# Attention and two expert layers on one core: the turned scores, the sums and the weight pieces in another order, and an opening on other engines

**Trace summary.** How to read it: one execution, slowest core, us unless ns; L and a number is a source line. 1 busy time by engine, 2 the same in 40 slices (tenths; PEclk the granted TensorE clock), 3 DMA queues, 4 the chain that set the end, 5 groups by cost and what they waited for, 6 DMA issues and landing times.

```text
span 904.9 us, 15455 instructions
## 1 busy us (share of the span) xinstructions
PE 889.4 (98%) x5646; PEld 831.8 (92%) x5646; DVE 507.4 (56%) x1017; ACT 500.9 (55%) x997; POOL 202.5 (22%) x199
## 2 busy tenths in 40 slices
PE   8989999999999999999999999999999999999998
PEld 6878899999999999999999989999899998999997
DVE  4776865535445445331113688576576576576565
ACT  4566645455444545421232788666576566566665
POOL 9652452443424343211543000000000000000000
PEclk9999999999999999999999999999999999999999
DMA  5775423233232332203310600200200200200001
GB/s 137 190 197 137 105 63 93 67 80 73 54 97 57 78 82 55 66 14 96 118 62 14 235 1 1 70 1 1 70 0 0 70 0 0 70 0 0 35 1 36
DMA packets 52005, 57.09 MB, mean 63 GB/s; under 512 B 25201, under 2 KB 35930, under 8 KB 51946
## 3 DMA queue, kind: packets, MB, share of 16 engines
q1 hardware_dynamic: 51658, 56.10, 22.4%
q10 hardware_dynamic: 288, 0.20, 0.1%
HBM read 37.16 MB, written 9.49 MB: 52 GB/s over the span
## 4 chain that ended last, share of the span: by engine, by line
PE 85%; DVE 1%; ACT 1%; issue 0%; POOL 0%; POOLq 0%; DVEq 0%
PE M_ps L725 8%; PE M_ps L727 8%; PE M_ps L726 8%; PE S_ps L818 5%; PE S_ps L817 5%; PE S_ps L816 5%; PE O_ps L790 4%; PE O_ps L788 4%; PE O_ps L789 4%; PE M_ps L790 4%; PE M_ps L788 4%; PE M_ps L789 4%; PE M_ps L735 3%; PE M_ps L737 3%; PE M_ps L736 3%; PE T_ps L817 2%
## 5 line engine op out<-in xcount | busy, mean ns | idle before, releaser
L725 PE MATMUL M_ps<-x,w_h 128*128 128x288 f32 x576 | 171.2, 297 | 0.5 <-DVE m_tmp L917 0.5
L726 PE MATMUL M_ps<-x,w_l 128*128 128x288 f32 x576 | 169.6, 294 | 0.0
L727 PE MATMUL M_ps<-x,w_h 128*128 128x288 f32 x576 | 169.6, 294 | 0.0
L725 PEld LDWEIGHTS M_ps<-x,w_h 128*128 128x128 f32 x576 | 108.1, 188 | 2.3 <-DVE m_tmp L917 0.7
L726 PEld LDWEIGHTS M_ps<-x,w_l 128*128 128x128 f32 x576 | 108.2, 188 | 0.1
L727 PEld LDWEIGHTS M_ps<-x,w_h 128*128 128x128 f32 x576 | 108.1, 188 | 0.0
L1200 ACT ACTIVATE away<-rest 128x384 f32<-128x384 f32 x96 | 50.5, 526 | 98.9 <-DVE rest L995 98.9
L852 DVE TENSOR_REDUCE neg_max<-S_ps 128x1 fp32r<-128x192 f32 (+4 forms) x160 | 71.1, 483 | 59.3 <-PE S_ps L624 59.1
L1306 POOL TENSOR_TENSOR h_l<-h_f,h_h 128x288 fp32r<-128x288 f32 x48 | 39.7, 826 | 224.0 <-ACT h_h L1133 224.0
L917 DVE TENSOR_TENSOR m_tmp<-M_ps,m_tmp 128x288 f32<-128x288 f32 x48 | 21.9, 457 | 118.3 <-PE M_ps L727 118.2
L1105 ACT ACTIVATE pt_h<-T_ps 128x448 fp32r<-128x448 f32 (+1 forms) x88 | 44.2, 502 | 73.1 <-PE T_ps L674 72.6
(11 more groups left out here) (132 smaller groups left out, 2285.0 us busy)
## 6 DMA issues: line engine op xcount, KB each, us to landing
qk_hl<-qk_hm SPq DMA_DIRECT2D x64, 144.0 KB, 2.5
qk_raw<-qT SPq DMA_DIRECT2D x32, 144.0 KB, 2.9
qk_raw<-kT SPq DMA_DIRECT2D x32, 144.0 KB, 3.2
w_raw<-w SPq DMA_DIRECT2D x12, 384.0 KB, 4.6
y_d<-y_out SPq DMA_DIRECT2D x32, 144.0 KB, 1.8
y_raw<-y_d SPq DMA_DIRECT2D x6, 768.0 KB, 4.7
out<-o_out SPq DMA_DIRECT2D x17, 256.0 KB, 2.1
win_raw<-w_in SPq DMA_DIRECT2D x16, 256.0 KB, 6.9
```

The source lines that it names most:

```text
L725: mm(o, w_h, x_h, start=k == 0, stop=False)
L726: mm(o, w_l, x_h, start=False, stop=False)
L727: last = mm(o, w_h, x_l, start=False, stop=k == KM - 1)
```

**Old kernel.**

- median of 3 (lowest, highest): 906.62 us (904.78, 908.18)
- the profiled execution, its span: 906.71 us, 904.9 us
- TensorE matmul busy: 889.4 us, 98%
- VectorE busy: 507.4 us, 56%
- ScalarE busy: 500.9 us, 55%
- GpSimd busy: 202.5 us, 22%
- TensorE's share of the chain that ended last: 85%
- TensorE busy in 0 to 20 us: 16.7 of 20 us
- TensorE busy in 60 to 80 us, granted clock: 16.7 of 20 us, 0.91
- TensorE busy in 100 to 120 us: 18.2 of 20 us

**Computes.**

```python
scores = scale * np.matmul(q, k.transpose(0, 1, 3, 2))        # (4, 8, 576, 576), scale = 1/8
scores = np.where(block_i >= block_j, scores, -1e9)           # blocks of 64 positions
scores = scores - np.max(scores, axis=-1, keepdims=True)
attn = np.exp(scores)
attn = attn / (np.sum(attn, axis=-1, keepdims=True) + 1e-09)
x = heads_joined(np.matmul(attn, v))                          # (2304, 512)
h = np.maximum(np.maximum(x @ w1, x @ w2), x @ w3)            # (2304, 768)
x = h @ w_out                                                 # (2304, 512)
h = x @ w_in                                                  # (2304, 2048)
out = (h * np.cos(h)) @ w_out2                                # (2304, 512)
```

**Change tried.** TensorE's `bare` list has `x2` ahead of `vA`. VectorE's has `sums` ahead of the weight pieces, `inverse` and `norm_low` ahead of `s4`. ScalarE's has `norm_high` ahead of `x3` and `take` ahead of the weight pieces. The weights are split in periods 7 to 13 and not 9 to 13. In the opening GpSimd sets the fill matmuls' operand, k of the first two heads is loaded through ScalarE's queue, ScalarE also rounds head 1, three fill matmuls go, and the memsets of the values' buffers come after the remainders of head 0. The `inv_soon` step of SyncE stands next to where `inv_in` of that head stood.

```diff
--- before.py
+++ after.py
@@ -87,24 +87,25 @@
 
 LAG = {"x1": 1, "x2": 1, "x3": 1, "x4": 1, "vA": 2, "vB": 2, "vC": 2, "vD": 2, "take": 2, "sum": 2, "inv": 3, "inv_out": 3,
        "inv_in": 4, "norm0": 5, "norm1": 4, "norm_high": 4, "norm_low": 4, "split": -1, "load": -1, "load_v": 0, "split_v": 1,
-       "sums": 2, "inverse": 3, "spread": 3, "norm": 3, "high_soon": 3, "low_soon": 3}
+       "sums": 2, "inverse": 3, "spread": 3, "norm": 3, "high_soon": 3, "low_soon": 3, "inv_soon": 3}
 
 
 TURNED = H
 SOON = TURNED - 1
+NEXT = TURNED + 1
 SQUARE = 32
 LAG = {"full": LAG, "bare": LAG}
 PE_PERIOD = {
-    "bare": ["s1", "s0", "x1", "vA", "x2", "s4", "x3", "x4", "vB", "m", "vC", "vD"],
+    "bare": ["s1", "s0", "x1", "x2", "vA", "s4", "x3", "x4", "vB", "m", "vC", "vD"],
     "full": ["vA", "s1", "vB", "s0", "x1", "x2", "vC", "vD", "G1", "x3", "s4", "G3", "x4", "m", "G2"],
 }
 DVE_PERIOD = {
-    "bare": ["s1", "s0", "s4", "inverse", "spread", "norm", "norm_low", "W1", "low_soon", "x1", "x2", "x3", "x4", "W2", "sums"],
+    "bare": ["s1", "s0", "inverse", "norm_low", "s4", "spread", "norm", "low_soon", "sums", "W1", "W2"],
     "full": ["s0", "inv", "norm1", "norm0", "x1", "s1", "norm_low", "G1", "x2", "s4", "x3", "G3", "W1", "G2",
              "x4", "W2"],
 }
 ACT_PERIOD = {
-    "bare": ["x1", "x2", "x3", "norm_high", "x4", "m", "W1", "W2", "take", "high_soon"],
+    "bare": ["x1", "x2", "norm_high", "x3", "x4", "m", "high_soon", "take", "W1", "W2"],
     "full": ["W1", "x1", "x2", "norm_high", "take", "G1", "x3", "split", "G3", "m", "x4", "W2", "G2"],
 }
 POOL_PERIOD = {
@@ -113,7 +114,7 @@
 }
 SP_PERIOD = {
     "bare": ["load", "copy_k", "W1", "copy_q", "W2", "load_v"],
-    "full": ["inv_in", "load", "G1", "sum", "inv_out", "copy_q", "W1", "load_v", "W2", "copy_k", "G3", "m", "G2"],
+    "full": ["inv_in", "load", "G1", "sum", "inv_out", "copy_q", "W1", "load_v", "W2", "copy_k", "G3", "m", "G2", "inv_soon"],
 }
 
 G_SLOTS = [0] * 11 + [5, 5, 5, 6, 5, 5, 5, 5] + [6, 5, 6, 5, 6, 5, 6, 5] + [6, 5, 6, 5, 5, 5, 5, 5, 5]
@@ -136,7 +137,7 @@
 N_WIDE = 6
 LATER = 16
 
-W_SPLIT = {9: (0, 1, 2), 10: (3,), 11: (4, 5, 6, 7, 8, 9), 12: (10, 11, 12, 13, 14, 15, 16),
+W_SPLIT = {7: (0,), 8: (1,), 9: (2, 3), 10: (4, 5), 11: (6, 7, 8, 9, 10), 12: (11, 12, 13, 14, 15, 16),
            13: (17, 18, 19, 20, 21, 22, 23)}
 W_LOADS = {3: (0,), 4: (1,), 5: (2,), 6: (3,), 7: (4,), 8: (5,), 9: (6, 7), 10: (8, 9), 11: (10, 11, 12, 13),
            12: (14, 15, 16, 17)}
@@ -177,10 +178,10 @@
 
 
 
-WARM = 12
+WARM = 9
 FILL = 512
 
-ZEROED = 10
+ZEROED = 4
 
 
 def walk(step, names, weights=()):
@@ -206,7 +207,7 @@
 
 
 
-FIRST_ITEM = {"load": 2, "load_v": 1, "split": 1}
+FIRST_ITEM = {"load": 2, "load_v": 1, "split": 2}
 
 
 def program(nc, qT, kT, v, w1, w2, w3, w_out, w_in, w_out2, ident_in, y_d, out):
@@ -358,6 +359,7 @@
         maxed = {s: sem("maxed_" + s) for s in SCORES}
         m_turned, m_high = sem("m_turned"), sem("m_high")
         marked, rows_set, rows_zero, rows_copied = sem("marked"), sem("rows_set"), sem("rows_zero"), sem("rows_copied")
+        odd_ones, even_ones, v_set = sem("odd_ones"), sem("even_ones"), sem("v_set")
         turned = {s: sem("turned_" + s) for s in STEPS}
         exped = {s: sem("exped_" + s) for s in STEPS}
         pt_low = {s: sem("pt_low_" + s) for s in STEPS}
@@ -525,15 +527,15 @@
                     sum_in(n)
                 elif name == "inv_out" and n % 2 and n >= TURNED:
                     inv_out(n)
-                elif name == "inv_in" and n % 2 and n >= TURNED:
+                elif (name == "inv_in" and n % 2 and n > NEXT) or (name == "inv_soon" and n == NEXT):
                     inv_in(n)
                 elif name == "weights":
                     load_wide(n)
                 elif name == "G" and GROUPS[n][1] == "out":
                     store_y(n)
 
-            load(0)
-            load(1)
+            for n in range(2):
+                sp.dma_start(qk_raw[0:D, n, 0:S], qT[0, n]).then_inc(qk_loaded[n], 16)
             load_v(0)
 
             sp.wait_ge(rows_zero, ZEROED)
@@ -681,7 +683,7 @@
                     if n < N_WHOLE:
                         pe.wait_ge(v_loaded[n // 2 % 2], 48 * (n // 4 + 1))
                         if n == 0:
-                            pe.wait_ge(rows_zero, ZEROED)
+                            pe.wait_ge(v_set, 3)
                     else:
                         pe.wait_ge(v_low, n + 1 - N_WHOLE)
                     if n > 0:
@@ -946,9 +948,6 @@
                 elif name == "weights":
                     split_weights(n)
 
-            V.memset(idle[:, 0:FILL].bitcast(F32), 0.0).then_inc(warm_set, 1)
-
-
             V.memset(k_hm[D:P, 0, :].bitcast(F32), 1.0).then_inc(marked, 1)
             V.memset(q_hm[D:P, 0, :].bitcast(F32), 0.0).then_inc(marked, 1)
             dve.wait_ge(marked, 2)
@@ -963,6 +962,7 @@
                 V.tensor_scalar(rows[D:MARK_END, 0, at:at + MARKS * BLOCK].rearrange("p (b i) -> p b i", b=MARKS),
                                 ident[D:MARK_END, D:MARK_END].unsqueeze(2).broadcast_to([MARKS, MARKS, BLOCK]),
                                 value, None, ALU.mult).then_inc(rows_set, 1)
+            V.memset(v_pairs[0][:, :, :, D:], 1.0).then_inc(even_ones, 1)
             walk(step, DVE_PERIOD, W_SPLIT)
             for g in range(G_FIRST[N_PERIODS], N_GROUPS):
                 group(g)
@@ -1173,6 +1173,8 @@
                 A(whole_t[:, f % 2, :], turns[:], ACT.Identity, bias=neg_magic).then_inc(whole_done, 1)
 
             act.dma_start(ident[:], ident_in).then_inc(ident_in_sem, 16)
+            for n in range(2):
+                act.dma_start(qk_raw[0:D, n, S:2 * S], kT[0, n]).then_inc(qk_loaded[n], 16)
             act.wait_ge(consts_set, 1)
 
             A(scratch, half_pi, ACT.Exp)
@@ -1180,6 +1182,7 @@
 
             act.wait_ge(ident_in_sem, 16)
             A(ident_r[:], ident[:], ACT.Copy).then_inc(ident_set, 1)
+            qk_split(1)
             walk(step, ACT_PERIOD, W_SPLIT)
             for g in range(G_FIRST[N_PERIODS], N_GROUPS):
                 if g == HIDDEN_EARLY:
@@ -1275,6 +1278,18 @@
                     ALU.subtract).then_inc(k_low, 1)
 
                 pool.wait_ge(q_low, n + 1)
+                if n == 0:
+                    set_values()
+
+            def set_values():
+
+                pool.wait_ge(k_low, 1)
+                M(v_pairs[1][:, :, :, D:], 1.0).then_inc(odd_ones, 1)
+                pool.wait_ge(odd_ones, 1)
+                pool.wait_ge(even_ones, 1)
+                for part in v_pairs + [v_raw]:
+                    M(part[KEYS[4]:P, :, 4, :], 0.0).then_inc(v_set, 1)
+                pool.wait_ge(v_set, 3)
 
             def q_low_part(n):
                 pool.wait_ge(qk_high, n + 1)
@@ -1325,16 +1340,12 @@
                     qk_split(n)
 
 
+            M(idle[:, 0:FILL].bitcast(F32), 0.0).then_inc(warm_set, 1)
             M(q_hm[0:D, :, 0:PAD].bitcast(F32), 0.0).then_inc(rows_zero, 1)
             M(k_hm[0:D, :, S:].bitcast(F32), 0.0).then_inc(rows_zero, 1)
-            M(k_lh[:, :, S:].bitcast(F32), 0.0).then_inc(rows_zero, 1)
-            for part in v_pairs:
-                M(part[:, :, :, D:], 1.0).then_inc(rows_zero, 1)
-            pool.wait_ge(rows_zero, 5)
+            pool.wait_ge(warm_set, 1)
             M(qk_hm[D:P, 1:3, :].bitcast(F32), 0.0).then_inc(rows_zero, 1)
-            for part in v_pairs + [v_raw]:
-                M(part[KEYS[4]:P, :, 4, :], 0.0).then_inc(rows_zero, 1)
-            pool.wait_ge(rows_zero, 9)
+            pool.wait_ge(rows_zero, ZEROED - 1)
             M(k_hm[MAX_ROW:P, 1:3, :].bitcast(F32), 1.0).then_inc(rows_zero, 1)
             pool.wait_ge(rows_zero, ZEROED)
             walk(step, POOL_PERIOD)
```

**Effect.** Run time stayed within half a per cent, up by 0.48%.

| | before | after |
|---|---|---|
| median of 6 runs each (lowest, highest) | 906.84 us (904.78, 908.18) | 910.65 us (908.52, 912.31) |
| the profiled execution, its span | 906.71 us, 904.9 us | 912.19 us, 910.4 us |
| matmul busy | 889.4 us | 892.3 us |
| matmul busy and granted clock, 40 to 60 us | 19.2 of 20 us, 1.00 | 17.8 of 20 us, 0.92 |
| the same, 60 to 80 us | 16.7 of 20 us, 0.91 | 15.1 of 20 us, 0.84 |

The ratio is 1.0048, with a 95% interval of 1.003 to 1.0066: the kernel became slower by half a per cent, 3.8 us. The profiled execution lies in the upper part of the range of after, so its span shows 5.5 us.

The account below looks back on a forecast made before the run. TensorE, busy 98% of the span, was taken as the bound, with only its losses in the opening and first eleven heads winnable. 906.6 - 5.4 gained + 4.4 given back - 0.5 for fewer weight pieces = 905.1 us, range 900.8 to 908.8.

Parts of the forecast that it names:

- That the change can move only TensorE's small losses in the first eleven heads: Whole kernel: only TensorE's losses in the attention's opening and first eleven heads can be won; matmuls bind everything behind.
- The opening, 1.2 us to win: Attention's opening: second head's scores start 1.2 us earlier, with their rounding on ScalarE, the memset on GpSimd, three fills fewer.
- The waits for the sums' transpose, 3.5 + 0.7 us to win: Transposed-score stretch: values wait 3.2 us for this transpose; 3.5 us to win in one head, 0.7 from smaller waits.
- The remainder ahead of the last maximum, 2.4 us to pay as three waits of the transposition: VectorE's 1.52 us rounding remainder makes the maxima's transposition on TensorE wait about 0.8 us in three heads: 2.4 us lost.
- The pieces behind the sums, 2 us over three heads: VectorE's weight pieces, waiting for ScalarE's rounding, delay next head's maxima: 0.5 us for one, 1 for two; 2 us lost.
- That one such wait might make the clock fall again and the remainder hold the maxima by its full 1.5 us, about 910 us: Strongest slow case: a new wait drops the clock, remainders hold maxima 1.5 us; about 910 us. Slower by over 0.5%: 0.13.
- One weight piece fewer in each of two grouped periods, 0.5 us to win: Two grouped periods: one weight piece fewer in each may bring 0.5 us.

Follow-up runs that it names:

- both orders put back: Changed kernel with inverse and rounding's remainder behind the last maximum on VectorE, weight pieces ahead of the sums and of ScalarE's take: 906.52 us, ratio 1.0005.

**Why the prediction was wrong.**

**The main cause of the measured outcome.** VectorE's weight pieces (the remainders `w_l`) now stand behind the turn of the sums and ahead of the next head's maxima, and they are spread over more heads. Three times TensorE's last scores wait for those maxima: 1.73, 2.19 and 2.73 us, 6.65 us in all, where the kernel before had no such wait. About half of it (3.1 us) is not the pieces' own work: they stand beside GpSimd's work and take 5.73 us instead of 2.62. Behind each of the three waits the granted clock fell to 1.2 GHz, in a second measurement of the same kernel behind two of three; with the waits filled with other matmuls it stayed at 2.4 GHz, and the same three heads took 26.54 us instead of 30.94. The stretch of heads 2 to 11 took 66.79 us in the changed kernel and 59.66 in the kernel before. It took 60.04 us with the pieces put ahead of the sums (and on ScalarE ahead of the take), where the waits for the maxima were 0.4 us in all (906.75 us, ratio 1.002). It took 61.18 us with only the inverse and the rounding's remainder put back behind the last maximum, where the pieces ran at their own pace and the waits were 3.57 us (906.29 us, ratio 1.0011). It took 61.30 us with the pieces behind the sums but in fewer heads, one wait of 4.48 us and one fall (908.67 us, ratio 1.0039), and 59.67 us with both orders put back and the pieces spread (906.52 us, ratio 1.0005).

**That the change can move only TensorE's small losses in the first eleven heads: right for the main part, not for all.** From head 11 on the two kernels differ by only 0.7 us of 829. But that is 2.2 us won up to a wait of 1.74 us at about 415 us, which both kernels have, and 1.5 us lost to a fall of the clock behind it, which of the two executions compared only that of the changed kernel had.

**The opening, 1.2 us to win: right in mechanism, and less steady than forecast.** The trace of the changed kernel has 0.94 us, and its row shows ScalarE's maxima row as what ended the wait, as forecast. But of the seven profiled executions with this opening only three have head 2 at 15.2 us; three have it at 16.0, and one at 17.3, later than before (16.13). In one of these four the first scores took 1.25 us instead of 0.73. In the other three the granted clock fell to 0.50 for about 3 us from 8 or 9 us on; in one of them the load of k also came late and the first scores waited 1.57 us. Only one execution of the kernel before was profiled, so whether its opening is steadier is not shown.

**The waits for the sums' transpose, 3.5 + 0.7 us to win: half right.** The waits went, from 3.2 us to none. The fall of the clock that was counted in the 3.5 us did not go: there are now three, behind other waits.

**The remainder ahead of the last maximum, 2.4 us to pay as three waits of the transposition: wrong in its mechanism.** The transposition waited 0.33 us once. The step did cost, but through the place where it pushed the weight remainders: with it and the inverse put back, three waits were 3.1 us shorter and two of three falls of the clock went.

**The pieces behind the sums, 2 us over three heads: the step that failed.** The place was right, the size was not: "0.5 us for one piece and 1 us for two" measured 1.73, 2.19 and 2.73 us. Two things are missing from it. Even with the pieces at their own pace (0.69, 0.64 and 1.29 us for two) the three waits were 3.57 us. And the hold beside GpSimd, 3.1 us more, was put at nothing. The row that tells of it was used for another term: a remainder of VectorE took 1.52 us beside GpSimd's subtraction, and 0.76 us where GpSimd stood idle, and the 1.52 was taken as that step's own duration. The Trainium skill, "SBUF — State Buffer", section "SBUF: two separate sides", says that a VectorE instruction with two inputs in SBUF and a GpSimd instruction that reads SBUF take a shared port by turns, the later one waiting for the whole of the earlier. The trace agrees for subtraction against subtraction, 1.90 us in place of 0.69 with GpSimd's 1.40 us started 0.05 us ahead. It does not for a subtraction against GpSimd's rounding copy: one that started 0.24 us behind the copy took 0.64 us, and the copy 1.89 us instead of 1.14.

**That one such wait might make the clock fall again and the remainder hold the maxima by its full 1.5 us, about 910 us: the time came, the mechanism by half.** The clock fell, three times and not once; the remainder did not hold the maxima (0.33 us, once). That the two give the measured 910.65 us is in part luck. The chance was too small for what the kernel before showed, 2.18 us of idle time with four matmuls at 2.36 instead of 1.32 us behind it. A fall is worth 1.1 to 1.5 us by the filled waits (3.2 to 4.4 us for three) and 1.5 us behind the wait at 415 us, by the executions that had the fall (492.5 us from there to the end) and those that had not (491.0 us).

**One weight piece fewer in each of two grouped periods, 0.5 us to win: not settled.** From head 11 to the wait at 415 us the changed kernel needs 2.2 us less, but other parts of the change act there too, and no run takes this one back alone.

The sum had 5.4 us of gain and 4.4 of it given back. By the two traces compared, the gain was 0.9 us in the opening and 0.7 us behind head 11, and the middle lost 7.1 us, in which the gone waits are already counted.

**What to carry to other kernels.**

In a list that an engine walks in order, a step put "later, where it hurts nobody" stands in front of something of the next round: read what follows it around the end of the list, and count from when its own input arrives. Take the duration of a two-input VectorE step from a place where GpSimd works at the same time, if that is where it will stand: here it was 0.69 us alone and up to 1.90 us beside GpSimd. And put a price on each new wait of TensorE of some 2 us beyond its length, before calling a reordering a draw: a fall of the clock behind it cost 1.1 to 1.5 us here, and it has a chance and not a certainty. Of the 13 waits from 1.59 to 4.48 us between 40 and 130 us in the eight executions, ten were followed by a fall and three (1.91, 2.23 and 2.46 us) were not. So a single trace cannot price a reordering to a microsecond.

**What the runs showed that was not expected.**

GpSimd and VectorE did not always yield to each other in the same way. One weight remainder inside a rounding copy of GpSimd took 0.64 us while the copy took 1.89 us instead of 1.14; another, started inside such a copy that then took its usual 1.14 us, needed 1.33 us itself. What decides which of the two is held was not looked into.

The length of a wait alone does not decide whether the clock falls. A wait of 1.74 us at about 415 us is the same in all eight executions, and in three of them the clock fell behind it. In the opening it fell in three executions, in two of them with no wait over 0.7 us behind the first fill matmuls.

The opening with nine fill matmuls and not twelve came out in two ways at the same row. TensorE's timeline of the changed kernel, and then of the kernel with the pieces ahead of the sums, whose opening is the same:

```profile
5.72 0.73 PE L626 MATMUL S_ps<-qk_hm 72*128 72x192 f32 x4 [0.29 <-ACT qk_hm L1076]
...
6.29 0.94 PE L763 MATMUL O_ps<-h_h 128*128 128x512 f32 x3
```

```profile
5.72 1.25 PE L626 MATMUL S_ps<-qk_hm 72*128 72x192 f32 x4 [0.29 <-ACT qk_hm L1076]
...
6.78 1.63 PE L763 MATMUL O_ps<-h_h 128*128 128x512 f32 x3
```

The matmuls of the second took 1.7 times as long until about 10 us, and head 1 began at 11.32 instead of 10.46, though the granted clock is listed as 1.00 in both. Whether three more fills would make it steady was not tried.
